# Splitting w_in once during attention, ELU's minimum on ScalarE, and the router's last pieces four steps earlier, in a retention + mixture-of-experts kernel

**Profile.** How to read it: one execution, slowest core, us unless ns; L and a number is a source line. 1 busy time by engine, 2 the same in 40 slices (tenths; PEclk the granted TensorE clock), 3 DMA queues, 4 the chain that set the end, 5 groups by cost and what they waited for, 6 DMA issues and landing times.

```text
span 1170.2 us, 20841 instructions
## 1 busy us (share of the span) xinstructions
PE 1071.8 (92%) x6966; PEld 948.2 (81%) x6966; DVE 921.4 (79%) x2014; ACT 481.6 (41%) x905; POOL 393.9 (34%) x316
## 2 busy tenths in 40 slices
PE   8989993799989998999899989998999899989996
PEld 6888992588878887888788878887888788879985
DVE  3666666789978897789878987899689968993685
ACT  3434440234443444344434443444344434444443
POOL 4444440122333233323332333233323332234333
PEclk9999995799999999999999999999999999999999
DMA  8878860502110120003000300030004000300000
GB/s 205 222 188 215 196 154 10 171 1 80 66 36 19 44 100 27 27 9 135 27 28 0 144 27 28 0 144 27 28 0 144 27 28 0 144 27 28 1 1 27
DMA packets 106886, 81.44 MB, mean 70 GB/s; under 512 B 77392, under 2 KB 85712, under 8 KB 106704
## 3 DMA queue, kind: packets, MB, share of 16 engines
q1 hardware_dynamic: 99536, 62.01, 18.4%
q0 software_dynamic: 3840, 12.59, 3.3%
q10 hardware_dynamic: 3456, 6.29, 1.5%
HBM read 68.29 MB, written 12.58 MB: 69 GB/s over the span
## 4 chain that ended last, share of the span: by engine, by line
PE 44%; DVE 27%; issue 16%; DMA 7%; ACT 2%; POOL 1%; SPq 1%; DVEq 0%; POOLq 0%
PE bank L517 6%; PE bank L518 5%; PE bank L519 5%; PE bank L531 5%; DMA sb_shared<-in_k 4%; DVE sb_h_min L998 4%; PE bank L533 4%; PE bank L532 4%; DVE sb_h_exp L1003 3%; DVE sb_wa1l L981 3%; DMA sb_xg<-x_rows,sb_idx_next 3%; DVE sb_wa0l L981 3%; PE bank L401 2%; DVE sb_onehot L276 2%; PE bank L543 2%
## 5 line engine op out<-in xcount | busy, mean ns | idle before, releaser
L1169 POOL TENSOR_TENSOR sb_wb1l<-sb_w_out_raw,sb_wb1h 128x512 fp32r<-128x512 f32 x64 | 94.2, 1472 | 197.0 <-ACT sb_wb1h L613 197.0
L1169 POOL TENSOR_TENSOR sb_wb0l<-sb_w_out_raw,sb_wb0h 128x512 fp32r<-128x512 f32 x64 | 90.4, 1413 | 203.4 <-ACT sb_wb0h L613 203.2
L700 ACT ACTIVATE sb_h_exp<-sb_h_min 128x384 f32<-128x384 f32 x128 | 67.3, 526 | 205.6 <-DVE sb_h_min L998 205.1
L517 PE MATMUL bank<-sb_yTh,sb_wa0h 128*128 128x384 f32 x256 | 95.1, 372 | 11.0 <-DVE sb_wa0l L981 9.5
L517 PE MATMUL bank<-sb_yTh,sb_wa1h 128*128 128x384 f32 x256 | 88.9, 347 | 1.8 <-DVE sb_wa1l L981 1.8
L518 PE MATMUL bank<-sb_yTl,sb_wa0h 128*128 128x384 f32 x256 | 89.8, 351 | 0.0
L519 PE MATMUL bank<-sb_yTh,sb_wa0l 128*128 128x384 f32 x256 | 89.3, 349 | 0.0
L519 PE MATMUL bank<-sb_yTh,sb_wa1l 128*128 128x384 f32 x256 | 86.0, 336 | 0.0
L518 PE MATMUL bank<-sb_yTl,sb_wa1h 128*128 128x384 f32 x256 | 85.9, 335 | 0.0
L1169 POOL TENSOR_TENSOR sb_wb1l<-sb_shared,sb_wb1h 128x512 fp32r<-128x512 f32 x32 | 41.6, 1299 | 106.2 <-ACT sb_wb1h L613 106.2
L998 DVE TENSOR_SCALAR sb_h_min<-bank 128x384 f32<-128x384 f32 x128 | 69.9, 546 | 8.6 <-PE bank L519 8.6
(11 more groups left out here) (260 smaller groups left out, 3254.3 us busy)
## 6 DMA issues: line engine op xcount, KB each, us to landing
sb_shared<-in_moe_w SPq DMA_DIRECT2D x14, 2048.0 KB, 10.4
sb_shared<-in_q SPq DMA_DIRECT2D x24, 256.0 KB, 4.5
sb_shared<-in_k SPq DMA_DIRECT2D x24, 256.0 KB, 5.2
sb_shared<-in_v SPq DMA_DIRECT2D x24, 256.0 KB, 3.2
x_rows<-sb_x_out ACTq DMA_DIRECT2D x24, 256.0 KB, 4.6
sb_w_in_raw<-in_moe_w_in SPq DMA_DIRECT2D x16, 256.0 KB, 3.5
sb_w_out_raw<-in_moe_w_out SPq DMA_DIRECT2D x16, 256.0 KB, 4.1
sb_shared<-in_moe_w SPq DMA_DIRECT2D x4, 1024.0 KB, 6.1
```

What stands on the lines that cost most here:

```text
L517: mm(o, wa[r][0][:, j, :], a[0][:, j, :], start=(j == 0), stop=False)
L700: nc.scalar.activation(h_exp[:, :], h_min[:, :], ACT.Exp).then_inc(exp_ok, 1)
L1169: gp.tensor_tensor(wb[r][1][:, :], src[:, bass.ds(f, 1), :].rearrange("p o d -> p (o d)"), wb[r][0][:, :].bitcast(F32), ALU.subtract).then ...
```

**Starting point.**

| | before |
|---|---|
| time, median of 3 runs | 1176.23 us (1172.07 to 1177.39) |
| profiled execution's own time beside its span | the span is 1170.2 us |
| PE busy | 1071.8 us (92%) |
| PEld busy | 948.2 us (81%) |
| DVE busy | 921.4 us (79%) |
| ACT busy | 481.6 us (41%) |
| POOL busy | 393.9 us (34%) |
| granted TensorE clock, mean of the core | 0.971 |
| chain that ended last | PE 44%, DVE 27%, issue 16%, DMA 7% |

**Computes.**

```python
# q, k, v: (4, 8, 768, 64) float32
for t in range(S):                                   # decayed linear attention
    state = gamma * state + outer(k[:, :, t], v[:, :, t])
    y[:, :, t] = scale * (q[:, :, t] @ state)
x = y.transpose(0, 2, 1, 3).reshape(3072, 512)

logits = x @ w_gate                                  # 8 experts, 384 tokens each
# all (token, expert) pairs in order of falling logit: a token goes to the
# first expert that still has room; then, for each expert e,
x[mask_e] = np.maximum(x[mask_e] @ w1[e], 0.0) @ w2[e]      # 512 -> 1024 -> 512

h = x @ w_in                                         # 512 -> 2048
out = np.where(h > 0, h, np.exp(np.minimum(h, 0)) - 1) @ w_out   # 2048 -> 512
```

**Modification.**

`w_in` is loaded in pieces of 128 columns during attention, there split by ScalarE and GpSimd, and both parts stay on chip; the buffers of attention share their space with those of the slots. In the slots nothing of `w_in` is split. The minimum with zero on VectorE is gone: ScalarE computes Relu(-h) and then exp of its negative. ScalarE's split of `w_out` now stands between these two. On VectorE `beside()` stands behind the ELU instead of ahead of the wait for the exponential. The router's pieces move to earlier steps, several of them two in one step, with no step left free between a piece of VectorE and the matmul that reads it, and the gather goes from step STEPS - 4 to N1 + 9. A diff cut to the core:

```diff
     TensorE, up
-                pe.wait_ge(wa_lo, g + 1)
+                if i < N1:
+                    pe.wait_ge(wa_lo, slot * N1 + i + 1)
+                    high, low = [part[:, :, :] for part in wa[i % 2]]
+                else:
+                    high, low = [part[:, :, (i - N1) * P:(i - N1) * P + P] for part in w_in_s]
     TensorE, slot
-                for i in range(N1, STEPS - 4):
-                    up(g + i, i, i % 2, j * KT)
-                    if more and i == N1 + 1:
-                        count_wide(n + 7)
-                    if more and i == N1 + 4:
-                        totals(j + 1)
-                    if more and i == N1 + 6:
-                        bases(j + 1)
-                    if i >= N1 + 2:
-                        down(g + i - 2, i - 2, i % 2, j)
-                    if more and i == N1 + 2:
-                        spread_wide(n + 7)
-                (the four index groups in front of up(STEPS - 4))
+                for i in range(N1, STEPS):
...
+                    up(g + i, i, j)
+                    if more and i == N1:
+                        count_wide(n + 7)
+                    if more and i == N1 + 1:
+                        spread_wide(n + 7)
+                    if more and i == N1 + 2:
+                        totals(j + 1)
+                    if more and i == N1 + 3:
+                        bases(j + 1)
+                    if more and i in (N1 + 5, N1 + 6):
+                        index_group(j + 1, 2 * (i - N1 - 5))
+                        index_group(j + 1, 2 * (i - N1 - 5) + 1)
...
+                    if i >= N1 + 2:
+                        down(g + i - 2, i - 2, i % 2, j)
     ScalarE, a step with i >= N1
-                    act.wait_ge(min_ok, elu + 1)
-                    nc.scalar.activation(h_exp[:, :], h_min[:, :], ACT.Exp).then_inc(exp_ok, 1)
-                    if i != N1:
-                        ahead()
-                    split_b(g, i, r, slot, f)
+                    nc.scalar.activation(h_exp[i % 2][:, :], h, ACT.Relu, scale=-1.0).then_inc(neg_ok, 1)
+                    split_b(g, i, slot)
+                    act.wait_ge(neg_ok, elu + 1)
+                    nc.scalar.activation(h_exp[i % 2][:, :], h_exp[i % 2][:, :], ACT.Exp, scale=-1.0).then_inc(exp_ok, 1)
     VectorE, a step with i >= N1
-                    dve.wait_ge(w1_done, g + 1)
-                    vec.tensor_scalar(h_min[:, :], h, 0.0, None, ALU.min).then_inc(min_ok, 1)
-                    beside()
-                    if i == N1:
-                        ahead()
                     dve.wait_ge(exp_ok, elu + 1)
                     link(vec.tensor_scalar(h_exp, h_exp, 1.0, None, ALU.subtract))
                     vec.scalar_tensor_tensor(out=h_elu, in0=h, scalar=0.0, in1=h_exp, op0=ALU.max, op1=ALU.add)
-                    if i != N1:
-                        ahead()
+                    beside()
     VectorE, slot
-                before = {STEPS - 4: lambda: indices(j + 1),
-                beside = {N1 + 1: pred_wide(n + 7), N1 + 2: (pick_wide(n + 7, again=False), current()),
-                          N1 + 3: finish_a1, N1 + 4: finish_a2, N1 + 5: finish_a3,
-                          N1 + 6: (finish_b, finish_b2), N1 + 11: close_expert,
-                          STEPS - 4: begin_stage, STEPS - 3: (make_keys(), masks()),
-                for m in range(GROUPS):
-                    beside[N1 + 7 + m] = lambda m=m: onehots(m)
+                beside = {N1: pred_wide(n + 7),
+                          N1 + 1: (pick_wide(n + 7, again=False), current(), finish_a1),
+                          N1 + 2: (finish_a2, finish_a3),
+                          N1 + 3: (finish_b, finish_b2),
+                          N1 + 4: (onehots(0), onehots(1)),
+                          N1 + 5: (onehots(2), onehots(3)),
+                          N1 + 6: close_expert, N1 + 7: indices(j + 1),
+                          N1 + 8: begin_stage, N1 + 9: (make_keys(), masks()),
     ScalarE and GpSimd, in attention, a piece f of w_in for each of the first 16 tiles
+                copy(w_in_s[0][:, :, bass.ds(f * P, P)], w_in_raw[r][:, :, :]).then_inc(win_hi, 1)
+                gp.tensor_tensor(w_in_s[1][:, :, bass.ds(f * P, P)], w_in_raw[r][:, :, :],
+                                 w_in_s[0][:, :, bass.ds(f * P, P)].bitcast(F32), ALU.subtract).then_inc(win_lo, 1)
     GpSimd, slot
-                    if more and i == STEPS - 4:
+                    if more and i == N1 + 9:
                         gather(j + 1)
```

More of the change, by code:

```diff
@@ L139, in build, with sb_early @@
-        slab = [shared[:, 512 * i:512 * i + 512] for i in range(16)]
+        early = ExitStack()
+        def sb_early(name, shape, dt=F32):
+            return early.enter_context(nc.sbuf_tensor("sb_" + name, shape, dt))
+        slabs = sb_early("slabs", [P, 16 * 512])
+        slab = [slabs[:, 512 * i:512 * i + 512] for i in range(16)]
         q_in, k_in, v_in = slab[0:2], slab[2:4], slab[4:6]
         qT, kT, q_dec = slab[6:8], slab[8:10], slab[10:12]
-        scores = [shared[:, 512 * (12 + 2 * r):512 * (14 + 2 * r)] for r in range(2)]
@@ L143, in build @@
[L143 to L152, removed]
@@ L153, in build @@
-        w_gate_sb = sb("w_gate_sb", [P, KT, E])
+        scores = [slabs[:, 512 * (12 + 2 * r):512 * (14 + 2 * r)] for r in range(2)]
+        k_dec = [sb_early(f"k_dec{r}", [P, 512]) for r in range(2)]
+        tables = sb_early("tables", [P, n_tables])
+        state = [sb_early(f"state{r}", [P, PAIRS, P]) for r in range(2)]
+        state_dec = sb_early("state_dec", [P, PAIRS, P])
+        x_out = [sb_early(f"x_out{r}", [P, DM]) for r in range(2)]
+        x_parts = [[sb_early(f"x_part{r}{z}", [P, KT, P], BF16) for z in "hml"] for r in range(2)]
@@ L155, in build @@
+        x_rest = sb_early("x_rest", [P, DM])[:, :]
+        w_gate_hm = sb_early("w_gate_hm", [P, KT, 2 * E], BF16)
+        w_gate_l = sb_early("w_gate_l", [P, KT, E], BF16)
+        w_gate_rest = sb_early("w_gate_rest", [P, KT, E])
+        w_gate_sb = sb_early("w_gate_sb", [P, KT, E])
+        w_in_raw = [sb_early(f"w_in_raw{r}", [P, KT, P]) for r in range(2)]
+        early.close()
+        w1_raw = sb("w1_raw", [P, KT, F1])
+        w2_raw = sb("w2_raw", [P, N1, DM])
         wa = [[sb(f"wa{r}{z}", [P, KT, P], F32R) for z in "hl"] for r in range(2)]
@@ L161, in build @@
         o_rows = sb("o_rows", [P, TB, DM])
[L162 to L165, removed]
+        h_exp = [sb(f"h_exp{r}", [P, CAP]) for r in range(2)]
+        h_elu = [sb(f"h_elu{r}", [P, CAP]) for r in range(2)]
         lg_second = sb("lg_second", [P, E])
@@ L211, in build @@
         payload = sb("payload", [P, TILES, TB], F16)
-        onehot = sb("onehot", [P, TILES, P], F16)
+        onehot = [sb(f"onehot{r}", [P, TPG, P], F16) for r in range(2)]
         idx_f = sb("idx_f", [P, TB])
@@ L217, in build @@
         ceil_e = sb("ceil_e", [P, E])
-        ident_ld, c_ld, gate_ld = sem("ident_ld"), sem("c_ld"), sem("gate_ld")
+        ident_ld, c_ld, tables_ld, gate_ld = sem("ident_ld"), sem("c_ld"), sem("tables_ld"), sem("gate_ld")
         wres_ld = sem("wres_ld")
+        win_ld = [sem(f"win_ld{r}") for r in range(2)]
+        win_hi, win_lo, neg_ok = sem("win_hi"), sem("win_lo"), sem("neg_ok")
         w1_ld, w2_ld = sem("w1_ld"), sem("w2_ld")
@@ L301, in keep_weights @@
             def keep_weights(f):
[L303 to L310, removed]
-                    sp.dma_start(w_gate_sb[:, :, :], w_gate.rearrange("(k p) e -> p k e", p=P)).then_inc(gate_ld, 16)
[L312 to L320, removed]
+                wait(sp, win_lo, f - 1)
+                sp.dma_start(w_in_raw[f % 2][:, :, :], w_in[:, f * P:f * P + P].rearrange("(k p) f -> p k f", p=P))\
+                  .then_inc(win_ld[f % 2], 16)
+                sp.dma_start(w_out_raw[:, f, :], w_out[f * P:f * P + P, :]).then_inc(wres_ld, 16)
+            for n in range(TILES):
+                load(n, n % 2, 0, [a[n // CPB, n % CPB] for a in views])
+                if n == 0:
+                    sp.dma_start(w_gate_sb[:, :, :], w_gate.rearrange("(k p) e -> p k e", p=P)).then_inc(gate_ld, 16)
+                if n < N2:
+                    keep_weights(n)
             def load_expert(s):
@@ L426, in gate, with warm_up @@
                 last.then_inc(lg_done, 1)
+            def warm_up(times):
+                for _ in range(times):
+                    mm(bank[4][:, :], state[0][:, 0, :], state[0][:, :, :].rearrange("p j d -> p (j d)"), start=True, stop=True)
             def keep_clock(times):
                 for _ in range(times):
[L431 removed]
+                    mm(bank[4][:, 0:CLOCK], const("ident"), cst[:, 0:CLOCK], start=True, stop=True)
             pe.wait_ge(init_ok, 1)
[L434 removed]
+            warm_up(3)
             pe.wait_ge(ident_ld, 16)
[L436 removed]
             transpose_qk(0, 0, 0)
@@ L513, in up @@
                     if i == 0:
-                        pe.wait_ge(xT_lo, first_of + j + 1)
```

(84 more changed lines are left out.)

185 lines of the change are left out of this document (82 added, 103 removed).

**Estimate beforehand.** TensorE was taken to bound the slots; 12.5 us added less 8.2 us removed gave +30 us over seven slots, with -3 for the last slot and 0 to +4 for attention: 1203 us, likely range 1155 to 1222 us.

**Outcome.** Change in run time: +8.1%.

The change made the kernel slower: 1268.84 us (median of 4 runs, 1266.11 to 1271.06) against 1174.7 us (median of 4), a ratio of 1.0805 with a 95% interval of 1.0782 to 1.0829. The prediction had the side right and the size wrong: 27 us slower than the times it started from, where 94 us were measured.

A forecast was written before the change was run, and what follows sets the result against it.

The forecast's parts named there:

- the waits for the router's pieces: TensorE in each slot: router matmuls stall about 0.5 us plus their piece, together 12.5 us a slot added.
- what is removed: In each slot that routes for the next: 4.8 us around the gather plus 3.4 us of small waits, 8.2 us.
- the gather's exposed latency: Last down to first transpose: 4.04 us less 0.23 goes, plus about 1.0 us of low clock, 4.8 us a slot.
- the small waits: From the start of the shared layers to the gather: 3.4 us more of TensorE's waiting can go.
- the sum: Per slot, 12.5 us added against 8.2 us removed: net +4.3 us in seven slots, +30 us.
- the gather's wait: Behind it the next up took about 1.0 us longer at a lower clock, counted as removed in each slot.
- the subtraction of 1: VectorE's step between exponential and ELU, priced at 0.37 us in the way from a down to the router's piece.
- Attention and the first routing: Attention, held by its loads and TensorE, gets a copy and a subtraction a tile: about 0 to +4 us.
- the last slot: The slot that routes for no next one loses its small waits: -3 us.
- the strongest counter-case: Pieces arrive within the up, stalls stay under 2 us a slot, 8.2 us gain stands: 1132 us; chance of faster 0.22.

**Why the prediction had the side right and the size wrong.**

**The main cause.** The kernel became 94 us slower because of the order inside a step, and not because of w_in. ScalarE's split of w_out waits for the `down` of two steps ago; the change put the exponential behind this split, the ELU and then the router's piece behind the exponential, and TensorE needs the piece right after its next `up`. With the exponential moved ahead of the split and nothing else changed, the kernel took 1135.7 us instead of 1268.8 us, 3% less than before the change; with only the router's piece moved ahead of the exponential it took 1148.3 us. Either link undone is enough to be below the kernel before.

**Right: the waits for the router's pieces.** The prediction put them at 1.9 (spread), 2.6 (totals), 3.2 (bases) and twice 2.4 us (index groups), 12.5 us a slot. The timeline after has 1.4, 2.4, 3.3 and twice 2.2 us (1.66 ahead of the first index group of a pair, 0.56 ahead of the second), 11.6 us.

**Right, in part by luck: what is removed.** The prediction said 8.2 us a slot, the gather's exposed latency and the small waits. A version with both links undone and the gather one step earlier than before had slots of 111.2 us against 119.45 us before, 8.2 us less. But only 6.7 us of that lie where the prediction had it, between the first step with w_in and the end of the transposes; 1.6 us lie in the expert's own steps, where it had expected nothing. In the changed kernel 4.0 us of the gain can be seen apart from the new waits: from the ninth to the fifteenth step with w_in a slot fell from 30.8 to 26.8 us.

**Wrong: the sum had only the waits, and not what waits and the new order bring with them.** It put the added cost at 12.5 us a slot and the net at 4.3 us; measured were 12.6 us net. Three terms were missing. Taken away one at a time they give 23, 28 and 26 us, 77 us together, where the prediction was 67 us short; they overlap, so they don't add up exactly.
- The clock. Behind a wait of 2.4 us the granted clock was 0.58 over the next `down`, which is mostly the lower level, 1.2 GHz, and 9 matmuls of 512 columns took 3.52 us instead of 2.08 us. The prediction saw this behind the gather's wait (1.0 us a slot) and took it off as a gain, but gave the new waits none. With filler matmuls that fill the two longest waits and hardly lengthen them, the kernel took 1245.7 us: 23 us less.
- The token splits, VectorE's subtractions for the low parts of the next slot's tokens. Two of the four share the place of the router's pieces and so moved behind the ELU as well; the prediction left them out altogether. TensorE waited 0.9 us at a transpose and again inside the next slot's first `up`, which took 4.2 us instead of 2.1 us. With these splits alone ahead of the exponential the kernel took 1240.4 us: 28 us less.
- VectorE beside GpSimd. The prediction priced the subtraction of 1 at 0.37 us from its row before. It took 1.1 us, because the new order starts it while GpSimd subtracts w_out's low part: 121 of 128 did, and ended 0.21 to 0.23 us behind GpSimd. With GpSimd held back until the ELU the kernel took 1242.9 us: 26 us less. A row's duration holds for the neighbours that it was measured beside.

In one slot these terms nearly close: waits of 11.6 us for the pieces, 1.2 us for a hidden value's low part that met GpSimd, 3.0 us at the token splits, 3.3 us of low clock and 0.4 us more for the index groups' matmuls in four parts make 19.5 us. Less 8.2 us removed that is 11.3 us; measured were 130.15 us against 119.37 us, 10.8 us. In four of the other six slots the low clock lasted clearly longer, and the mean period came to 131.0 us.

**Wrong, small: attention and the last slot.** Attention and the first routing were put at 0 to 4 us and cost 6.2 us in the profiled execution (5 to 10 us in the nine traces with this attention); the last slot was to gain 3 us and lost 0.5 us.

**Wrong in the strongest counter-case.** It held that the pieces might arrive within the `up` by running ahead. They can't: the piece depends through the split on a `down` that TensorE itself issues just before. What could have turned the outcome was one line of order on ScalarE, and that would have been 1135.7 us.

**What to carry to other kernels.**

When engines run in program order, follow one value around the loop through every engine, with all waits that stand ahead of it in each program and not only its own: a split that nobody is in a hurry for, put ahead of an exponential that everybody needs, cost 133 us here. Ask of every place that moves what else is hung on it, and price a wait of the matmul engine with the clock that follows it. And less work on a busy engine is worth what it is worth only once the order lets the others use it: the same relief of VectorE made the kernel 8% slower in one order and 3% faster in another.

**What the runs showed of the hardware that was not expected.**

A VectorE subtraction of a constant, 128x384 float32 from and to on-chip memory, took 359 ns alone (with the exponential moved ahead of the split) and 1095 ns on average when it started beside GpSimd's two-tensor subtraction of 1.28 us: in 121 of 128 cases it started second and ended 0.21 to 0.23 us behind GpSimd's, at three times its own length. Where it started first it kept its length: in the kernel before GpSimd began during 21 of the 128, and these took 0.35 us. Operations with two tensors were hit too: the one-hots went from 950 to 1418 ns, and a subtraction for a hidden value, 0.56 us alone, took 2.16 us in one case beside the issue of the gather and the next subtraction on GpSimd. The Trainium skill, GPSIMD Engine Reference, section Specifications, says that GpSimd's interfaces to SBUF are shared with VectorE, and that VectorE's instructions in a two-port mode or with two SBUF inputs contend. The trace agrees for two SBUF inputs, with 1418 against 950 ns for the one-hots. The subtraction of a constant has one input; that it runs in a two-port mode no trace names, but it slowed down all the same, to 1095 from 359 ns.

TensorE's clock fell to its lower level behind waits of 2.4 us, and the wait alone does not tell whether it does. In the changed kernel the wait of 2.40 us for `totals` has one of 1.41 us ahead of it, with one `up` of 2.4 us between them, and the `down` behind it took 2.8 to 3.8 us in seven of seven slots, where it takes 2.2 us at the full clock. With the router's piece moved ahead of the exponential the same 2.40 us stand without the 1.41 us, and `down` was slow in four of seven slots (3.0 to 3.7 us). Behind the waits for the index groups, 1.66 and 0.56 us, it was slow in eight of fourteen cases. The stretches below, from the view of windows of the changed kernel, are the `down` behind the wait of 2.40 us for `totals` in two slots, and a `down` behind the second wait of 1.66 us for the one-hots that was not slowed:

```profile
412.38:416.12 3.74, 3.74 (x9) 2.95 (x10) 0.09 (x1) 0.00 (x0) 0.00 (x0) 0.54 0.00 0
...
544.99:548.51 3.52, 3.52 (x10) 2.77 (x10) 0.14 (x1) 0.00 (x0) 0.00 (x0) 0.58 0.00 0
574.54:576.71 2.17, 2.17 (x14) 1.78 (x12) 0.20 (x1) 0.00 (x0) 0.00 (x0) 1.00 0.00 0
```

(The columns are the stretch and its length, the busy time of PE, PEld, DVE, ACT and POOL, the granted clock, the share of the DMA engines and GB/s.) Matmuls whose result nobody reads, put into the waits, held the clock at 1.00 over the `down` behind `totals` and the one behind `bases`.
